# Reordering the entry of a fused attention and two-MLP kernel: later v, two-quarter w_in1, attention by halves, weight sums on GpSimd

## The diff under test

The loads of v's first pair of tiles (1 MB) move from behind the ninth q and k load to behind the first two quarters of w_in1, which now go out straight behind q and k. w_in1's raw place shrinks from four quarters to two that are used in turn, so the third and fourth quarter wait for GpSimd's remainders. The four transposes of v on VectorE leave the loop of squares and stand around the norm steps. The turned attention lies in two banks and is rounded, subtracted and consumed by halves. Two of the first four combinations of x move from GpSimd to VectorE; the four combinations of folded w_in1 quarters 1, 2 and 3 move from VectorE to GpSimd. The order of gating and splitting in group 0, the place of the ScalarE weight splits (one per place, from k = 3), and the place of the next step's x work in the seventh step (k later by 3) change as well.

```diff
 X_POOL = 4
-TURN_AT = (17, 18, 19, 20)
 WARM_START = 4
...
     split_loads = [4, 6, 8]
-    V_AFTER = 8
     order = sorted(range(len(loads)), key=lambda c: c + 2.5 * (c in split_loads))
...
 
-        qk_places = [(56 + 2 * t) if t < 15 else 2 * (t - 15) if t < 43 else 116 if t == 43 else 86 for t, n in loads]
+        qk_places = [(56 + 2 * t) if t < 15 else 2 * (t - 15) if t < 43 else 116 if t == 43 else 130 for t, n in loads]
         qk = [at(kb, f"qk{c}", [P, 2, n, C], F32) for c, (kb, (t, n)) in enumerate(zip(qk_places, loads))]
...
         w_out1_raw = at(116, "w_out1_raw", [P, NF, C], F32)
-        w_in1_raw = at(148, "w_in1_raw", [P, QUARTERS, KC, BANK], F32)
+        w_in1_raw = at(122, "w_in1_raw", [P, 2, KC, BANK], F32)
         qk_hi = at(148, "qk_hi", [P, 2, 2, QK_TILES, C], F32R)
...
         scores, sums = acc[:, 0], acc[:, 1]
+        turned = [bank_a[:, 0:C], bank_c[:, 0:C]]
         fold_bank = [[acc[:, 0, 0], acc[:, 0, 1]], [bank_b, bank_c], [acc[:, 1, 0], acc[:, 1, 1]],
...
                 sp.dma_start(qk[c][:, 1], k_tiles[:, t:t + n, :]).then_inc(qk_loaded[c], 16)
-                if c == V_AFTER:
+            sp.dma_start(tau_sb[:, :], tau.to_broadcast([P, 1])).then_inc(tau_loaded, 16)
+            for g in range(QUARTERS):
+                if g >= 2:
+                    sp.wait_ge(w_in1_lo_ready, g - 1)
+                sp.dma_start(w_in1_raw[:, g % 2], w_in1_rows[g]).then_inc(w_in1_loaded[g], 16)
+                if g == 1:
                     load_v(0)
-            sp.dma_start(tau_sb[:, :], tau.to_broadcast([P, 1])).then_inc(tau_loaded, 16)
-            sp.wait_ge(scored, max(order.index(c) + 1 for c in split_loads))
-            for g in range(QUARTERS):
-                sp.dma_start(w_in1_raw[:, g], w_in1_rows[g]).then_inc(w_in1_loaded[g], 16)
+            sp.wait_ge(w_in1_lo_ready, QUARTERS)
             sp.wait_ge(scored, len(loads))
...
             sp.dma_start(w_out1_raw[:, :, :], w_out1_rows).then_inc(w_out1_loaded, 16)
-            sp.wait_ge(wi_lo_ready, 8)
+            sp.wait_ge(wi_lo_ready, 12)
             load_v(1)
...
                 if u + 2 < GROUPS:
-                    sp.wait_ge(wi_lo_ready, 2 * (GROUPS + u + 1))
+                    sp.wait_ge(wi_lo_ready, 3 * (GROUPS + u + 1))
                     load_wu(u + 2)
...
 
-            pool.wait_ge(v_turned, 4)
-            for i, (a, b) in enumerate(((0, 1), (2, 4), (2, 0), (3, 5))):
-                if i in (1, 3):
-                    pool.wait_ge(x_combined, i // 2 + 1)
+            def w_in1_low(g):
+                pool.wait_ge(w_in1_hi_ready, g + 1)
+                nc.gpsimd.tensor_tensor(w_in1_lo[:, g], w_in1_raw[:, g % 2], w_in1_hi[:, g].bitcast(F32),
+                                        ALU.subtract).then_inc(w_in1_lo_ready, 1)
+
+            def combine_x0(i, a, b):
+                pool.wait_ge(v_turned, 4)
+                pool.wait_ge(x_combined, i)
                 nc.gpsimd.tensor_tensor(xr[:, 4 + i, :], xr[:, a, :], xr[:, b, :], ALU.subtract).then_inc(x_combined, 1)
-            for g in range(QUARTERS):
-                pool.wait_ge(w_in1_hi_ready, g + 1)
-                nc.gpsimd.tensor_tensor(w_in1_lo[:, g], w_in1_raw[:, g], w_in1_hi[:, g].bitcast(F32),
-                                        ALU.subtract).then_inc(w_in1_lo_ready, 1)
+
+            for g in range(3):
+                w_in1_low(g)
+            w_in1_low(3)
+            combine_x0(2, 2, 0)
+            combine_x0(3, 3, 5)
             for i in range(X_POOL, COMBOS):
...
                 pool.wait_ge(wi_hi_ready, ready)
-                pool.wait_ge(wi_lo_ready, 2 * u)
-                for part in (slice(0, 4), slice(4, 7)):
+                pool.wait_ge(wi_lo_ready, 3 * u)
+                for part in (slice(0, 2), slice(2, 4), slice(4, 7)):
                     nc.gpsimd.tensor_tensor(wi_lo[:, g, part, cols], raw[:, part.start + 1:part.stop + 1, :],
...
 
+            def combine_w1(g):
+                raw = wr[g]
+                pool.wait_ge(fold0_read, g)
+                pool.wait_ge(fold1_read, g)
+                if g == 1:
+                    pool.wait_ge(wi_lo_ready, 6)
+                nc.gpsimd.tensor_tensor(raw[:, 4], raw[:, 0], raw[:, 2], ALU.add).then_inc(w1_combined, 1)
+                nc.gpsimd.tensor_tensor(raw[:, 6], raw[:, 1], raw[:, 0], ALU.subtract).then_inc(w1_combined, 1)
+                pool.wait_ge(w1_combined, 4 * g - 3)
+                nc.gpsimd.tensor_tensor(raw[:, 5], raw[:, 4], raw[:, 1], ALU.subtract).then_inc(w1_combined, 1)
+                pool.wait_ge(w1_combined, 4 * g - 1)
+                nc.gpsimd.tensor_tensor(raw[:, 7], raw[:, 3], raw[:, 5], ALU.subtract).then_inc(w1_combined, 1)
+
+            combine_w1(1)
             for u in range(2, GROUPS):
...
                         split_wo1(at_)
+                if u in (2, 3):
+                    combine_w1(u)
                 wi_low(wr[u // 2][:, :, u % 2 * P:(u % 2 + 1) * P], u, u - 1)
...
                 if u >= 2:
-                    pool.wait_ge(wi_lo_ready, 2 * (GROUPS + u - 1))
+                    pool.wait_ge(wi_lo_ready, 3 * (GROUPS + u - 1))
                 nc.gpsimd.tensor_tensor(raw[:, 4], raw[:, 0], raw[:, 2], ALU.add).then_inc(w2_combined, 1)
...
 
-            pe.wait_ge(exps_ready, KC)
             for m in range(KC):
+                pe.wait_ge(exps_ready, m + 1)
                 for j in range(KC):
-                    mm = nc.tensor.transpose(bank_a[:, j * C + m * P:j * C + (m + 1) * P],
-                                             att[:, m, j * P:(j + 1) * P], ident[:, :])
-            mm.then_inc(att_turned, 1)
+                    mm = nc.tensor.transpose(turned[m][:, j * P:(j + 1) * P], att[:, m, j * P:(j + 1) * P], ident[:, :])
+                mm.then_inc(att_turned, 1)
             keep_warm(WARM_SPLIT)
...
                     pe.wait_ge(w_in1_lo_ready, g + 1)
+                if g == 0:
+                    pe.wait_ge(att_T_lo_ready, m + 1)
                 parts = [(att_T_hi, w_in1_hi), (att_T_hi, w_in1_lo), (att_T_lo, w_in1_hi)]
...
 
-            pe.wait_ge(att_T_lo_ready, 1)
             for g in range(QUARTERS - 1):
...
                 if s == 0 and g < 2:
-                    pe.wait_ge(wi_lo_ready, 4)
+                    pe.wait_ge(wi_lo_ready, 6)
                 elif s % PAIRS == 0:
-                    pe.wait_ge(wi_lo_ready, 2 * (s // PAIRS * GROUPS + g + 1))
+                    pe.wait_ge(wi_lo_ready, 3 * (s // PAIRS * GROUPS + g + 1))
                 inputs(B11)
...
                 act.wait_ge(w_in1_loaded[g], 16)
-                nc.scalar.activation(w_in1_hi[:, g], w_in1_raw[:, g], ACT.Copy).then_inc(w_in1_hi_ready, 1)
+                nc.scalar.activation(w_in1_hi[:, g], w_in1_raw[:, g % 2], ACT.Copy).then_inc(w_in1_hi_ready, 1)
 
...
                     act.wait_ge(hid_made[C21], GROUPS * (s - 1))
-                elif i == 0 and s == 1:
-                    act.wait_ge(wo_lo_ready, NF)
+                elif s == 1:
+                    act.wait_ge(wo_lo_ready, 4 * (i // 2 + 1))
                 if s < PAIRS:
...
 
-            for i in range(2):
-                split_x(0, i)
             split_w_in1(2)
+            split_w_in1(3)
+            split_x(0, 0)
             for m in range(KC):
...
                                      accum_out=row_sum[:, m:m + 1]).then_inc(exps_ready, 1)
-            split_w_in1(3)
-            act.wait_ge(att_turned, 1)
-            nc.scalar.activation(att_T_hi[:, :, :], bank_a[:, :].rearrange("p (j i) -> p j i", j=KC), ACT.Copy) \
-                .then_inc(att_T_hi_ready, 1)
-            for i in range(2, COMBOS):
+            for m in range(KC):
+                act.wait_ge(att_turned, m + 1)
+                nc.scalar.activation(att_T_hi[:, :, m * P:(m + 1) * P], turned[m].rearrange("p (j i) -> p j i", j=KC),
+                                     ACT.Copy).then_inc(att_T_hi_ready, 1)
+            for i in range(1, 4):
                 split_x(0, i)
...
                                  scale=inv_sum[:, 0:1]).then_inc(w0_hi_ready, 1)
+            split_x(0, 4)
             act.wait_ge(w0_combined, 1)
...
                                  scale=inv_sum[:, 1:2]).then_inc(w0_hi_ready, 1)
+            split_x(0, 5)
             act.wait_ge(w0_combined, 4)
             nc.scalar.activation(wi_hi[:, 0, S1:S4 + 1, :], wr[0][:, 4:8, :], ACT.Copy).then_inc(w0_hi_ready, 1)
+            split_x(0, 6)
 
...
                         read_fold(3)
-                    if k < 6:
-                        split_wi1(k + 2)
+                    if 3 <= k < 8:
+                        split_wi1(k)
                 if 0 < s <= PAIRS:
...
                 if s + 1 < STEPS:
-                    i = k - (9 if s == 0 else 3 if s == MOVE else 6)
+                    i = k - (9 if s in (0, PAIRS) else 3 if s == MOVE else 6)
                     if 0 <= i < COMBOS:
...
                     split_gated(C22, G - 1)
+                if G == 1:
+                    split_wi1(2)
```

(62 more changed lines are left out.)

## What the kernel has to compute

```python
qn = q / (norm(q, axis=1, keepdims=True) + 1e-6)      # over the tokens
kn = k / (norm(k, axis=1, keepdims=True) + 1e-6)
s = kn.T @ qn / tau                                   # 256 x 256
a = exp(s - s.max(-1)); a /= a.sum(-1) + 1e-9
x = v @ a                                             # 6016 x 256
h = x @ w_in;  y = (h * clip(h + 3, 0, 6) / 6) @ w_out      # 256 -> 2048 -> 256
h = relu(y @ w_in2);  out = (h * h) @ w_out2                # 256 -> 2048 -> 256
```

## The kernel as it stood

| | |
|---|---|
| median of 3 runs | 1056.71 us (1056.17 to 1058.0) |
| profiled execution | 1058.27 us, span 1056.5 us |
| busy share of the span | PE 97%, VectorE 75%, ScalarE 63%, GpSimd 13% |
| first of the 12 fold-matmul groups on TensorE starts | at 64.66 us |
| first product of the first step starts | at 74.11 us |
| TensorE busy in 0 to 20 us, and in 20 to 40 us | 15.02 us, 15.93 us |
| TensorE busy in 60 to 70 us | 8.24 us, at a granted clock of 0.66 |
| GpSimd busy in 80 to 110 us | 28.01 us |
| TensorE waits after 116 us | 2.1 us in all |

### One profiled run, no edit

One profiled execution on the slowest core, in us unless ns is written; L12 is line 12 of the kernel. 1 busy time (PEld: TensorE's weight loads), 2 busy tenths in 40 slices (PEclk: granted clock), 3 DMA queues, 4 the chain that ended last, 5 costly groups with the idle time before them and its releaser, 6 DMA issues.

```text
span 1056.5 us, 13553 instructions
## 1 busy us (share of the span) xinstructions
PE 1029.6 (97%) x4624; PEld 864.5 (82%) x4624; DVE 793.7 (75%) x1210; ACT 668.0 (63%) x1119; POOL 135.5 (13%) x147
## 2 busy tenths in 40 slices
PE   8888999999999999999999999999999999999997
PEld 6766788888888888888998878888888888888996
DVE  5778887876876886886877887787787787787765
ACT  6567566666666666666767665666665666565653
POOL 3479300000000000100136640000000000000000
PEclk9989999999999999999999999999999999999999
DMA  9631101101101101101012200003003002100101
GB/s 325 227 115 41 41 1 40 41 1 41 41 1 40 36 1 40 31 12 54 15 40 81 75 21 31 1 1 80 0 1 80 1 1 75 41 1 0 41 1 35
DMA packets 68836, 46.21 MB, mean 44 GB/s; under 512 B 51104, under 2 KB 60832, under 8 KB 68768
## 3 DMA queue, kind: packets, MB, share of 16 engines
q1 hardware_dynamic: 68768, 45.36, 14.4%
HBM read 33.03 MB, written 12.32 MB: 43 GB/s over the span
## 4 chain that ended last, share of the span: by engine, by line
PE 84%; POOL 4%; DMA 3%; SPq 3%; DVE 3%; issue 1%; ACT 1%; DVEq 0%; POOLq 0%; ACTq 0%
PE acc L509 15%; PE acc L505 15%; PE acc L506 15%; PE bank_bc L482 7%; PE bank_bc L484 7%; PE bank_bc L483 7%; PE bank_a L483 4%; PE bank_a L484 4%; PE bank_a L482 4%; PE bank_e L484 2%; PE bank_e L483 2%; PE bank_e L482 2%; SPq L251 2%; POOL wi_lo L372 1%; DVE gated_lo L900 1%
## 5 line engine op out<-in xcount | busy, mean ns | idle before, releaser
L900 DVE TENSOR_TENSOR gated_lo<-gated,gated_hi 128x512 fp32r<-128x512 f32 (+1 forms) x384 | 269.8, 704 | 117.0 <-ACT gated_hi L692 116.7
L505 PE MATMUL acc<-gated_hi,wo_lo 128*128 128x512 f32 (+1 forms) x768 | 296.1, 386 | 0.6 <-ACT gated_hi L692 0.5
L509 PE MATMUL acc<-gated_lo,wo_hi 128*128 128x512 f32 (+1 forms) x768 | 296.1, 386 | 0.7 <-DVE gated_lo L900 0.7
L506 PE MATMUL acc<-gated_hi,wo_hi 128*128 128x512 f32 (+1 forms) x768 | 295.9, 385 | 0.0
L692 ACT ACTIVATE gated_hi<-gated 128x512 fp32r<-128x512 f32 (+1 forms) x384 | 236.0, 615 | 29.0 <-PE acc L509 27.4
L505 PEld LDWEIGHTS acc<-gated_hi,wo_lo 128*128 128x128 f32 x768 | 144.2, 188 | 28.5 <-ACT gated_hi L692 1.4
L509 PEld LDWEIGHTS acc<-gated_lo,wo_hi 128*128 128x128 f32 x768 | 144.2, 188 | 28.5 <-DVE gated_lo L900 1.5
L506 PEld LDWEIGHTS acc<-gated_hi,wo_hi 128*128 128x128 f32 x768 | 144.2, 188 | 26.9
L482 PE MATMUL bank_bc<-xs_hi,wi_hi 128*128 128x512 f32 (+1 forms) x384 | 149.0, 388 | 5.2 <-DVE h L919 2.3
L483 PE MATMUL bank_bc<-xs_lo,wi_hi 128*128 128x512 f32 (+1 forms) x384 | 148.0, 385 | 0.0
L484 PE MATMUL bank_bc<-xs_hi,wi_lo 128*128 128x512 f32 (+1 forms) x384 | 148.0, 385 | 0.0
(11 more groups left out here) (123 smaller groups left out, 1339.3 us busy)
## 6 DMA issues: line engine op xcount, KB each, us to landing
qk<-q_dram SPq DMA_DIRECT2D x10, 512.0 KB, 8.3
qk<-k_dram SPq DMA_DIRECT2D x10, 512.0 KB, 9.3
v_raw<-v_dram SPq DMA_DIRECT2D x40, 128.0 KB, 3.2
y_dram<-y_sb SPq DMA_DIRECT2D x10, 512.0 KB, 2.6
xr<-y_dram SPq DMA_DIRECT2D x10, 512.0 KB, 5.0
out_dram<-out_sb SPq DMA_DIRECT2D x40, 128.0 KB, 2.5
w_in_raw<-w_in_dram SPq DMA_DIRECT2D x4, 512.0 KB, 5.9
w_out_raw<-w_out_dram SPq DMA_DIRECT2D x1, 2048.0 KB, 9.2
```

What stands on the lines that cost most here:

```text
L505: nc.tensor.matmul(to, wo_lo[:, f, cols], gated_hi[:, tile, 0:n], start=(upper and g == 0), stop=False)
L506: nc.tensor.matmul(to, wo_hi[:, f, cols], gated_hi[:, tile, 0:n], start=False, stop=False)
L509: mm = nc.tensor.matmul(to, wo_hi[:, f, cols], gated_lo[:, tile, 0:n], start=False, stop=(not upper and g == GROUPS - 1))
L900: nc.vector.tensor_tensor(gated_lo[:, tile, 0:n], gated[:, tile, 0:n], gated_hi[:, tile, 0:n].bitcast(F32), ALU.subtract) \
```

## Timing with the edit

The edit saved 0.99% of the run time.

| | before | changed |
|---|---|---|
| median of 4 runs | 1057.36 us (1056.17 to 1059.89) | 1047.07 us (1046.79 to 1048.17) |
| profiled execution | 1058.27 us, span 1056.5 us | 1046.79 us, span 1044.7 us |
| TensorE busy, 0 to 20 us and 20 to 40 us | 15.02, 15.93 us | 16.71, 19.71 us |
| root of the norms starts | 54.12 us | 45.59 us |
| scoring ends (the warm-up matmuls behind it start) | 54.81 us | 48.38 us |

The ratio is 0.9901, with a 95% interval of 0.9881 to 0.9922: the change takes 8 to 13 us off. The span fell by 11.8 us, and the table divides it by stages: 7.09 us at the first product of group 0, 3.43 us from there to group 2 (22.88 us became 19.45), and 1.28 us behind it (959.51 us became 958.23).

The account below looks back on a forecast made before the run. TensorE was taken to bound the kernel, so only its waits could be won: about 5 us at the fold's start, 2 in the first groups, 1 at the seventh step, sum 8 us, giving 1048.7 us, within 1045.5 to 1053.5.

Parts of the forecast that it names:

- 5 us at the start of the fold: Entry: scoring ends about 4 us earlier, the norm chain comes forward as much, and turning by halves adds up to 1 us.
- 2 us in the first groups: First groups: taking the combinations off VectorE and gating the first tile sooner should win about 2 us.
- 1 us at the turn to the second MLP: Seventh step, 1.41 of 20 us idle: moving the x work behind GpSimd's should win about 1 us.
- scoring and the norm chain: Entry: scoring ends about 4 us earlier, and the norm chain must come forward as much, or nothing is won.
- Scoring was forecast to end 4 us earlier: Entry: with v behind, TensorE's 3.98 us load-queue wait for q and k goes wholly, so scoring ends about 4 us earlier.
- The root was forecast at about 49 us: Norm chain: with w_in1 directly behind q and k and v's transposes out of the squares' loop, root at about 49, from 54.12.
- the v transposes that now stand ahead of the norm steps: Norm chain: two transposes of v now stand in the chain behind the root and take back under 1 us.
- Turning and folding by halves: Attention ahead of the fold: turning by halves adds up to 1 us to the gain.
- The rival way to the slow side: First groups: GpSimd's 8.9 us of combinations make low weights late, giving about 1061 us; held unlikely, slower 0.02.
- the named one: Seventh step: moving the x work behind GpSimd's was the cause named for winning about 1 us.

## Looking back

### Why the prediction was right, and where its terms were off

The forecast was 1048.7 us within 1045.5 to 1053.5: 8 us off the 1056.71 that was then the median, as the sum of 5 us at the start of the fold, 2 us in the first groups and 1 us at the turn to the second MLP. The kernel took 1047.07 us, 10.3 us less than before by the medians and 11.8 us by the spans.

**The main cause is the order of the loads: v behind q, k and half of w_in1, and w_in1 directly behind q and k.** It is the largest part of what brought the fold, from which TensorE runs almost without a gap, from 64.66 to 58.50 us, 6.2 us earlier. With v alone put back behind the ninth load, TensorE waited 3.51 us for the tenth load again, the fold started 3.5 us later and the kernel took 1051.66 us (0.9927 of the kernel before, where the changed kernel has 0.9901). With w_in1 alone held back as before, scoring still ended at 49.3 us, but the exponentials came 3.4 us later behind the late fourth quarter and the kernel took 1050.03 us (0.9915). So both halves of the order are needed. How the 6.2 us divide between them is not shown: both losses reached the fold by the same late fourth quarter, and no run undid both.

**How the loads reach the fold.** The forecast took scoring and the norm chain as two things that must both come forward. That was right, but only the second bounds the fold. In the kernel before, TensorE's wait counted because w_in1's loads were held until the three split loads had been scored: q and k landed at 35.4 us, scoring reached that point at 47.20, the split of the second quarter began at 53.16 and the root at 54.12. In the changed kernel nothing waits for scoring on this way. Its end had slack in both kernels: the scores were complete at about 54.8 us and taken up at 59.29 before, and at 48.4 and 50.12 us after.

**Scoring was forecast to end 4 us earlier, by the wait for the tenth load; it ended 6.4 us earlier.** The mechanism was right and the size short. Of the 6.4 us, the wait is 3.8. About 1.7 us is the granted clock: the 32 matmuls behind the wait took 8.87 us before, where the clock was granted at 0.54 from 36.6 to 40.2 us, and 7.07 to 7.18 us in the changed kernel and with v put back. As that kernel had a wait of 3.51 us and no slow clock behind it, the 1.7 us is not a sure part of the wait's price. Another 0.7 us is an earlier landing of the third load, which varies between runs with the same order (its matmuls started at 9.10 to 10.40 us in the changed kernel and its six variants), and is no gain of the change.

**The root was forecast at about 49 us; it came at 45.59.** That it was the w_in1 split in ScalarE's queue that held it was right: with w_in1 held back the root started at 47.94, right behind the second split. The sums of squares, for which it now waits, were complete 6.4 us sooner on VectorE (42.51 instead of 48.95 us); the four transposes of v that left that loop, 0.69 us each, are up to 2.8 of it. I was too careful with the v transposes that now stand ahead of the norm steps; v had landed when VectorE reached them. That was in part luck: in four other kernels with the same order of loads and transposes VectorE waited 0.4 to 1.4 us for v there, and the root came at 45.63 to 46.44 us, which cost nothing at the fold.

**What the forecast did not see is why this lead of 8.5 us shrank to 6.2.** The inputs of the exponentials were complete 9.2 us sooner, at 51.9 instead of 61.1 us. But the two-quarter place makes the fourth quarter wait for GpSimd's remainder of the second, and its split stands ahead of the exponentials in ScalarE's queue. The exponentials started at 54.88 us, behind that split, an x split and a table load of 1.28 us. Putting the exponentials first moved them to 51.44 us; then two x combinations on VectorE, moved there by this change, became the limit, and the fold started at 56.95 us and partly at half clock. That kernel took 1045.62 us, with an interval that overlaps the changed kernel's. Turning and folding by halves was forecast to add up to 1 us: from the first exponential to the fold it took 4.40 us before and 3.62 after, 0.8 us less, with 1.48 us of x combinations on VectorE in between. No run undid the halves, so that they made this gain is not shown.

**In the first groups 2 us were forecast, and 3.4 us came.** From the first product of group 0 to that of group 2 it took 22.88 us and now 19.45. With the twelve weight combinations back on VectorE it took 23.36 us, with TensorE waiting 1.88 us in one place for a sum that stood behind them; about 1.5 of the 3.9 us lost are a fall of the granted clock behind that wait. With the old order of gating in group 0 it took 20.45 us. So the move to GpSimd is the larger part by far; what the new places of the ScalarE weight splits add was not tried. The rival way to the slow side, that GpSimd's 8.9 us of new work would bring the low weights late, did not come to pass: its entry work ended 6.4 us later (121.82 us), but the low weights that group 2 needs were done at 83.52 us, 2.95 us before its first product at 86.47, and those of group 3 at 90.09 us for a product at 96.88. This forecast rested on weights that are ready well ahead of their groups, and held.

**At the turn to the second MLP 1 us was forecast, and 1.2 us came, mainly for a reason that is not the named one.** TensorE's idle time between 590 and 650 us fell from 2.03 to 0.87 us; with the x work put back at its old place it was 1.06 us and the kernel took 1046.51 us. The size was right and the cause wrong; what did it stays open.

**One term was missing: the clock of the fold.** The fold and what lies up to group 0 took 9.45 us before and 8.52 in the changed kernel, since only one matmul of the fold was slowed by the half clock (0.70 us instead of 0.39) instead of six. Of the 7.1 us at group 0, 0.9 come from that. In the other kernels the same stretch took 8.86 to 9.68 us, so this profile was on the lucky side.

Three places of the Trainium skill bear on this. The Trainium skill's "DMA: Bandwidth & Descriptors", Specifications, gives 512 B as the smallest transfer that runs at line rate; v's rows are pieces of 64 fp32 values, 256 B, and this case's trace agrees with 127 to 184 GB/s in its valley against about 400 for q and k, though no run changed the size of the pieces. The Trainium skill's "GPSIMD Engine Reference", section 1, says that GpSimd shares its SBUF interface with VectorE and that VectorE instructions with two SBUF inputs contend for it; the trace agrees: the two x combinations took 1.48 us with GpSimd idle and 3.44 us with it busy. The Trainium skill's "TensorE: Matmul & The Clock Gate", Part 1, says that the number of matmuls at the low clock at a kernel's start varies from run to run of one kernel. The fold shows the same at a later place: four kernels whose code does not differ up to there slowed one, three, four and six of its matmuls.

### What to carry to other kernels

Load in the order in which the critical engine needs the bytes, and count a slow transfer by the time it holds the queue, not by its size: v's 1 MB made TensorE wait 3.5 to 3.8 us where it stood ahead of q and k, and behind them it reached the fold in no run. Ask of a wait that goes away whether anything urgent stood behind it: the end of scoring had slack, and the wait counted by what the same late loads held up on other engines. Then look at each in-order engine for the item that waits for a DMA ahead of something urgent, because once one such item is gone the next one shows (here the w_in1 splits ahead of the root, then the fourth quarter ahead of the exponentials, then the x combinations ahead of the attention's remainder). An engine without slack by its busy share can still take work, if its results are wanted later than it delivers them; compare the end of each result with the start of the instruction that needs it.

### What the runs showed of the hardware that I had not expected

- The granted clock after an idle time differed between runs. After 3.78 us of waiting for q and k, 32 matmuls took 8.87 us; after 3.51 us, in another kernel, they took 7.18 us. In the kernel with the combinations on VectorE, the granted clock fell about 1.5 us behind a wait of 1.88 us; matmuls went to 0.63 us each (1.2 GHz) for 3 us, which cost about 1.5 us on top of the wait.
- Two VectorE subtractions with both inputs in SBUF took 1.48 us together with GpSimd idle beside them and 3.44 us while a GpSimd subtraction of 2.36 us ran.
- A step of the norm chain on two values per partition (128x2) took 2.32 us before and 2.31 us with w_in1 held back, with GpSimd's w_in1 remainders running beside it, and 0.22 us in the changed kernel, where they had just ended. It stands between the root and the exponentials, so a small instruction can be dear by what runs beside it.
- The third load of q and k, with nothing different ahead of it, let TensorE start between 9.10 and 10.47 us in the eight kernels.
